# Order of a chunk's outputs and key-value sums on TensorE in a recurrent layer ahead of two mixtures of experts

### Which function is being tuned?

```python
for t in range(S):                       # B=4, H=8, S=768, D=48
    kt, vt, rt = (k[:, :, t], v[:, :, t], r[:, :, t])
    cur = np.einsum('bhd,bhe->bhde', u[None] * kt, vt)
    y[:, :, t] = np.einsum('bhd,bhde->bhe', rt, state + cur)
    state = w[None, :, :, None] * state + np.einsum('bhd,bhe->bhde', kt, vt)
# then x = y as 3072 rows of 384, and for each of 4 experts (F = 1024):
    h = np.maximum(x @ w1[e], 0.0)
    out += p[:, e:e + 1] * (h @ w2[e])
# and a second mixture of 8 experts, 384 rows each, chosen by logits = x @ w_gate
```

### Which lines change?

In each chunk TensorE issues `outputs` ahead of `summed` instead of behind it, in the loop over the first three batches and in the last batch. The instructions, their operands and their waits stay as they are, and no other engine's program changes.

```diff
@@ -1149,13 +1149,13 @@
             with eng.Fori(0, B - 1) as n:
                 for c in range(NC):
                     scores(n * NC + (c + 1), c + 1)
+                    outputs(n * NC + c, c)
                     summed(n * NC + c, c)
-                    outputs(n * NC + c, c)
             for g in range(TILES - NC, TILES):
                 if g + 1 < TILES:
                     scores(g + 1, (g + 1) % NC)
+                outputs(g, g % NC)
                 summed(g, g % NC)
-                outputs(g, g % NC)
```

### What did one profiled run look like?

The page is one execution under the profiler, slowest core; times in us unless marked ns, Lnnn a source line. Parts: engine busy times, 40 slices in busy tenths (PEclk is TensorE's granted clock), DMA queues, the critical chain, the costliest instruction groups (busy, mean ns, idle before and its releaser), DMA issues.

```text
span 1263.1 us, 22650 instructions
## 1 busy us (share of the span) xinstructions
PE 1198.6 (95%) x8534; PEld 1076.7 (85%) x8534; DVE 612.3 (48%) x1579; ACT 305.2 (24%) x663; POOL 391.4 (31%) x311
## 2 busy tenths in 40 slices
PE   5888999999999999999999999999998789999996
PEld 4777899999999999999999999997886678888996
DVE  9998322222222222224444288877564466665511
ACT  4776111111111111111111111112112223323451
POOL 5997500003400001700000620000004455566883
PEclk9999999999999999999999999999995789999998
DMA  7765300001200000300000100000041233333530
GB/s 260 254 249 214 93 0 0 0 0 37 63 0 0 0 0 0 112 0 13 12 12 0 31 19 25 25 25 26 9 136 54 92 126 104 110 124 113 159 103 26
DMA packets 29709, 82.92 MB, mean 66 GB/s; under 512 B 3936, under 2 KB 8416, under 8 KB 29664
## 3 DMA queue, kind: packets, MB, share of 16 engines
q1 hardware_dynamic: 26592, 72.89, 17.1%
q0 software_dynamic: 3072, 9.44, 2.2%
HBM read 72.88 MB, written 9.44 MB: 65 GB/s over the span
## 4 chain that ended last, share of the span: by engine, by line
PE 81%; DVE 10%; issue 5%; POOL 3%; DMA 1%; ACT 0%; DVEq 0%; ACTq 0%; SPq 0%; POOLq 0%
PE ps L1161 26%; PE ps L1163 25%; PE ps L1162 25%; PE ps L1282 2%; POOL w_lo L559 1%; DVE att L672 1%; DVE ks L651 1%; DVE rs L656 1%; DVE xs L680 1%; DMA rkv<-rkv_tok 1%; POOL xg L565 1%; PE ps L1296 1%; PE ps L1229 1%; POOL out L554 0%; PE ps L1330 0%
## 5 line engine op out<-in xcount | busy, mean ns | idle before, releaser
L742 DVE SCALAR_TENSOR_TENSOR h_lo<-ps,h_hi 128x512 fp32r<-128x512 f32 x176 | 121.6, 691 | 404.4 <-ACT h_hi L416 404.1
L1161 PE MATMUL ps<-w_hi,h_hi 128*128 128x384 f32 x904 | 310.4, 343 | 0.7 <-DVE h_lo L742 0.7
L1161 PE MATMUL ps<-xs,w_hi 128*128 (+2 forms) x768 | 298.3, 388 | 9.0 <-POOL w_lo L559 6.4
L1163 PE MATMUL ps<-w_hi,h_lo 128*128 128x384 f32 x904 | 305.1, 338 | 0.0
L1162 PE MATMUL ps<-w_lo,h_hi 128*128 128x384 f32 x904 | 304.4, 337 | 0.0
L1163 PE MATMUL ps<-xs,w_lo 128*128 (+2 forms) x768 | 295.0, 384 | 0.0
L1162 PE MATMUL ps<-xs,w_hi 128*128 (+2 forms) x768 | 294.8, 384 | 0.0
L416 ACT ACTIVATE h_hi<-ps 128x512 fp32r<-128x512 f32 x176 | 105.6, 600 | 624.7 <-PE ps L1163 624.7
L483 POOL TENSOR_TENSOR w_hi<-w_raw,zero_t 128x768 fp32r<-128x768 f32 x28 | 41.1, 1468 | 507.7 <-PE ps L1163 507.7
L559 POOL TENSOR_TENSOR w_lo<-w_raw,w_hi 128x768 fp32r<-128x768 f32 x64 | 116.1, 1836 | 262.3 <-ACT w_hi L436 262.0
L1161 PEld LDWEIGHTS ps<-w_hi,h_hi 128*128 128x128 f32 x904 | 170.5, 189 | 7.5 <-issue 1.1
(11 more groups left out here) (176 smaller groups left out, 1137.4 us busy)
## 6 DMA issues: line engine op xcount, KB each, us to landing
w_raw<-experts SPq DMA_DIRECT2D x96, 384.0 KB, 3.2
rkv<-rkv_tok SPq DMA_DIRECT2D x24, 576.0 KB, 4.6
rk<-rk_t SPq DMA_DIRECT2D x24, 512.0 KB, 3.5
x_rows<-x_tok SPq DMA_DIRECT2D x4, 768.0 KB, 3.5
gate_two<-w_gate_rows SPq DMA_DIRECT2D x4, 384.0 KB, 3.1
w_raw<-w_gate_rows SPq DMA_DIRECT2D x8, 192.0 KB, 2.4
x_rows<-x_tok SPq DMA_DIRECT2D x8, 192.0 KB, 1.9
xg<-x_rows,idx POOLq DMA_INDIRECT x24, 3.2
```

What stands on the lines that cost most here:

```text
L742: eng.scalar_tensor_tensor(out=h_lo[:, f % SLOTS, :], in0=ps[:, 4 + f % SLOTS, :], scalar=0.0, in1=h_hi[:, f % SLOTS, :].bitcast(fp32), op ...
L1161: eng.matmul(out, a_hi, b_hi_, start=first, stop=False)
L1163: return eng.matmul(out, a_lo, b_hi_, start=False, stop=last)
```

### How long did it take before?

| | before |
|---|---|
| time, median of 3 | 1262.93 us (1261.01 to 1264.63) |
| profiled execution: own time | 1264.91 us |
| its span | 1263.1 us |
| TensorE busy | 1198.6 us, 95% |
| VectorE busy | 612.3 us, 48% |
| ScalarE busy | 305.2 us, 24% |
| GpSimd busy | 391.4 us, 31% |
| DMA | 82.92 MB, mean 66 GB/s |

### What was expected?

VectorE, busy 10.00 of 10.00 us, was taken to bound the recurrent stage, so each chunk added zero; the end added 0.6 and 0.3 us: 1262.93 + 0.6 + 0.3 = 1263.8 us, range 1261.0 to 1267.0.

### Did it help?

About level: a run takes 0.44% more time than it did.

The changed kernel takes 1268.92 us (median of 19 runs, 1264.74 to 1272.10) against 1263.16 us for the kernel before, measured beside it: ratio 1.0044, 95% interval [1.0032, 1.0056]. It is slower by some 5.6 us (4.0 to 7.1). One of the 19 runs of the kernel before took 2044.72 us; it is in the median and not in the ratio.

A forecast was written before the change was run, and what follows sets the result against it.

The forecast's parts named there:

- VectorE sets the pace; the order costs each chunk nothing: Recurrent stage: VectorE, busy 10.00 of 10.00 us, never waits for the moved sums; about 0.3 us of margin per chunk.
- The stage keeps its length: Recurrent stage: with VectorE still never waiting, the new order adds zero for each chunk, leaving only the stage's end.
- state part, sums, st_sum, st, weight split: Stage's end: chunk 22's st_sum ends about 121.9 us, past the last st's 121.30 start; experts start about 0.6 us later.
- the later splits: Stage's end: the last st_sum, gating further weight splits, comes after the last outputs; estimated 0.3 us more.
- The rival that was named: Mid-stage: GpSimd's late st overruns the margin, 0.3 us in some 20 chunks, about 1270 us; slower by over 0.3%: chance 0.12.

The follow-up runs named there:

- second comparison: The changed kernel, without further edits, timed again beside the kernel before: 1268.9 us, ratio 1.0044 [1.0030, 1.0059].

### Why the prediction missed: the pipeline was judged full from its first chunk on

The forecast was 1263.8 us, no change; measured were 1268.92 us against 1263.16, slower by 0.44% (0.32 to 0.56%).

**The main cause.** The change loses its time in the first chunk, when the pipeline fills. Before, TensorE did chunk 0's key-value sums from 19.8 to 21.8 us, just while VectorE was still masking chunk 0's scores. Ordered behind the outputs, the sums have to wait until that mask is there: TensorE stands idle for 3.0 us and does them only at 24.8 us, and VectorE waits 1.36 us for them. VectorE is full soon after (10.00 of 10.00 us in each stretch from 35 to 105 us), so the delay is never made up: in mid-stage the changed kernel is 2.8 us late (mean of two traces of each kernel). With the new order in the first chunk of each of the first three batches alone, the idle time (3.1 us) and the wait (1.36 us) were the same, mid-stage was 2.3 us late, and at an equal granted clock the kernel was 2.2 us (1.6 to 2.8) slower than the kernel before. With the new order in 19 other chunks but neither there nor in the last two, the kernel took 1263.5 us, ratio 0.9992 [0.9976, 1.0009], and 0.1 us (-0.5 to 0.7) more at an equal clock.

**Of those 2.8 us** 1.8 are the order of the first chunk: from the start of the first scores to chunk 0's st it took 12.84 to 12.95 us in three traces with the new order there, and 11.06 and 11.13 in the two kernels that had the old order there and the new one elsewhere. Another 0.4 (0.6 and 0.2 in the two traces) came in chunk 1, where GpSimd and VectorE once more waited for the sums. From chunk 1's st to mid-stage all eight traces have 35.18 to 35.21 us. About 0.5 us stood ahead of the first mask, beside two copies of w_end that took 1.30 us in both traces of the kernel before and 2.0 to 2.1 in all others. They go with the moment at which a load landed, and whether the change has any part in that stays open. The last 0.1 is a later start of the first scores.

**TensorE's slow rate is a part of the 1.8 us.** Chunk 0's sums took 2.02 us in both kernels. The 16 matmuls of chunk 2's scores, which come behind them, took 2.08 us in the changed kernel and 1.16 us in the kernel before. With the changed kernel's first scores done three times over, to keep TensorE busy, the outputs ran at the fast rate and mid-stage came 1.0 to 1.2 us earlier; the sums behind them were slow again (1.89 us), and VectorE waited 0.37 us for them. At 1.10 us, the fast rate, they would have been done in time. That is an estimate; no run had them fast. The old order hides the slow sums behind the mask, the new one puts them ahead of VectorE.

**"VectorE sets the pace; the order costs each chunk nothing": right for the full pipeline.** From one st to another ten chunks on it took 43.89 us before and 43.86 after. The margin was put at 0.3 us (its terms give 0.38) and is 0.35 us in the trace: the sums end at 75.52 and VectorE takes them up at 75.87.

**"The stage keeps its length", a term of zero for each chunk: the step that failed.** The term is zero while the pipeline is full, from chunk 2 on, and about 2.2 us for chunks 0 and 1 together. The forecast took the slack of a chunk in mid-stage for that of chunk 0. In mid-stage VectorE comes to the sums long after they are done, because it is behind; in the first chunk it is not behind yet, and there the sums were what TensorE did while the mask was missing. The forecast has no row of the start of the stage.

**The end was seen, and half sized.** The chain "state part, sums, st_sum, st, weight split" was forecast to move the first expert matmul by 0.6 us (its terms add up to 121.81 us, which is 0.5 past 121.30) and the later splits by 0.3 more, an estimate without a row. It came out at 1.1 and 0.63 us: kernels with the new order in the last chunks took 60.35 to 60.81 us from mid-stage to the first expert matmul, those with the old one 59.44 to 59.55, and 177.92 against 177.29 us from there to the second expert's first weight split. The 0.63 us is ScalarE's weight splits, which wait for the last st_sum; that now comes behind the last outputs and sums. The last st itself moved against the one before it by 0.72 us, near the 0.6 forecast. The rest, 0.1 to 0.6 us, came in the chunks ahead of it and goes with one wait of GpSimd for its load: 1.51, 1.82, 1.87 and 2.00 us in the four traces with the new end, where mid-stage to the last st took 57.21, 57.50, 57.54 and 57.68 us, against 1.40 to 1.54 and 56.30 to 56.40 us with the old end. What makes the load late is not shown.

**The rival that was named** had a slower time too, 1270 us, but for another reason: the mid-stage margin overrun in each chunk. That did not happen: ten chunks took 43.86 us. The measured time is near the rival's by chance.

**The sum as measured**: 2.8 us at the start, 1.0 and 0.6 at the end (means of the two pairs of traces), 4.4 us by the time the second expert begins. Means of runs at an equal granted clock (0.982, 0.978, 0.977) differ by 3.9, 3.8 and 4.7 us, and a line through all runs gives 3.5 us (2.8 to 4.2) for the second comparison. That is a little under the 4.4 us of the traces, which hold the 0.5 us of the w_end copies. The measured 5.6 us (4.0 to 7.1), and 0.44% again (0.30 to 0.59%) in the second comparison, are more because the changed kernel's runs had a lower granted clock: 0.9775 on average against 0.9792 in the second comparison, worth 1.6 us at 0.94 us for each 0.001. Whether the change has any part in that clock is open; the kernel with the new order in the first chunk alone had 0.9804.

### What carries over to other kernels?

Slack that is read in the middle of a pipelined stage is slack that the slow engine's backlog has made; where the stage fills there is no backlog yet, so a swap on the fast engine must be worked through once more for the first and the last pass. Ask of the first pass what the engine does while the slow one is not ready: the block that needs nothing from it belongs there. Times of two kernels whose granted clocks differ are best compared clock by clock: here a loss of 2.2 us did not show in the plain medians. If a new order helps or is wanted in the middle, the first and last passes can keep the old one, at no cost in the instructions; with 19 of the 24 chunks in the new order the time was that of the kernel before.

### What did the runs show of the hardware?

TensorE ran at two rates in the first 28 us: 16 of the scores' matmuls took 2.08 us at first and 1.16 us later, about the ratio of 1.2 to 2.4 GHz. In the kernel before and the changed one the granted clock reads 1.00 in all of that stretch, so there the slow rate shows in the durations alone. In the kernel before, the fast rate came ahead of the scores at 23.82 us, after near-unbroken work from 17.79 us on; in the changed kernel, idle for 3.0 us up to 22.94, the scores at 26.76 were still slow (2.08 and, in a second trace, 1.92 us). With extra matmuls from 15.16 us on it was fast at 23.06 us, right after 2.99 us of idling, and slow again from 24.07 us. Here the granted clock does show the fall: 1.00 from 23 to 24 us, 0.62 in the next microsecond, 0.50 from 25 to 27 us, and 1.00 again from 28 us on. The moment varies too: two kernels with the same program up to there had the scores of chunk 2 at 1.16 and at 2.08 us.

The Trainium skill, "TensorE: Matmul & The Clock Gate", Part 1 (The HAM clock gate), says that the array's default state is throttled and that activity releases it. The traces agree, and the one with extra matmuls shows the return to the slow rate about 1 us after the idle time had ended.

VectorE's copy of w_end (48x192) took 0.26 us where GpSimd was idle at its start, and 0.94 to 1.08 us where GpSimd was multiplying already. The Trainium skill, "GPSIMD Engine Reference", section Specifications, says that GpSimd shares its SBUF interfaces with VectorE, with contention when VectorE's instruction is in a 2-port mode or has two SBUF inputs. The longer copies agree with such contention; which mode the copy ran in, and how much of its time is waiting, no trace here shows.

The granted clock differs between executions of one program (0.973 to 0.982 as a mean over the span in the changed kernel) and carries 7 us of run time, more than the change itself. The profiled executions show it lowered in the experts' part, at 0.5 to 0.8 in three slices from the 31st on.
